# Channel attention ahead of two MLPs: warm-up products on a constant, last chunks and softmax by halves of the channels, weights folded in plain fp32

**Profile.** The page is one execution under the profiler, slowest core; times in us unless marked ns, Lnnn a source line. Parts: engine busy times, 40 slices in busy tenths (PEclk is TensorE's granted clock), DMA queues, the critical chain, the costliest instruction groups (busy, mean ns, idle before and its releaser), DMA issues.

```text
span 1032.7 us, 21187 instructions
## 1 busy us (share of the span) xinstructions
PE 1015.8 (98%) x8718; PEld 1010.7 (98%) x8718; DVE 954.4 (92%) x1061; ACT 806.6 (78%) x875; POOL 1.5 (0%) x14
## 2 busy tenths in 40 slices
PE   7989999999999999999999999999999999999997
PEld 7979999999999999999999999999999999999997
DVE  7989989999999999999888679999999999999997
ACT  7868778788788787887777667877878788788775
POOL 0000000000000000000000000000000000000000
PEclk9999999999999999999999999999999999999999
DMA  8820010330322303304145401101101101101000
GB/s 288 298 92 1 22 58 22 113 130 25 113 77 77 113 22 113 134 21 164 37 164 235 161 24 37 42 2 41 42 2 42 42 1 42 42 2 41 22 22 21
DMA packets 18285, 76.03 MB, mean 74 GB/s; under 512 B 1808, under 2 KB 5904, under 8 KB 16144
## 3 DMA queue, kind: packets, MB, share of 16 engines
q1 hardware_dynamic: 18192, 74.72, 20.6%
HBM read 47.71 MB, written 27.00 MB: 72 GB/s over the span
## 4 chain that ended last, share of the span: by engine, by line
PE 96%; DVE 1%; ACT 1%; issue 1%; DMA 0%; DVEq 0%; ACTq 0%
PE banks L1238 31%; PE banks L1241 30%; PE banks L1242 30%; PE banks L1254 2%; PE banks L1256 2%; PE banks L1258 1%; PE banks L1264 0%; DMA qk_raw<-qk 0%; ACT w1in_hi L431 0%; ACT g_hi L575 0%; ACT work L521 0%; DVE wr L856 0%; DVE qk_lo L767 0%; DVE h L893 0%; DVE g_lo L965 0%
## 5 line engine op out<-in xcount | busy, mean ns | idle before, releaser
L1241 PE MATMUL banks<-g_lo,w1out 128*128 128x256 f32 (+1 forms) x768 | 212.1, 276 | 0.0
L1238 PE MATMUL banks<-g_hi,w1out 128*128 128x256 f32 (+1 forms) x768 | 212.0, 276 | 0.0
L1242 PE MATMUL banks<-g_hi,w1out 128*128 128x256 f32 (+1 forms) x768 | 211.9, 276 | 0.0
L1238 PE MATMUL banks<-xf_hi,h1w 128*128 128x256 f32 (+1 forms) x672 | 187.3, 279 | 2.9 <-ACT banks L478 2.0
L1238 PE MATMUL banks<-g_hi,o2w 128*128 128x256 f32 (+1 forms) x672 | 185.5, 276 | 1.3 <-DVE g_lo L959 1.2
L1241 PE MATMUL banks<-xf_lo,h1w 128*128 128x256 f32 (+1 forms) x672 | 186.4, 277 | 0.0
L1242 PE MATMUL banks<-xf_hi,h1w 128*128 128x256 f32 (+1 forms) x672 | 186.3, 277 | 0.0
L1241 PE MATMUL banks<-xf_lo,h2w 128*128 128x256 f32 (+1 forms) x672 | 185.5, 276 | 0.0
L1241 PE MATMUL banks<-g_lo,o2w 128*128 128x256 f32 (+1 forms) x672 | 185.5, 276 | 0.0
L1242 PE MATMUL banks<-xf_hi,h2w 128*128 128x256 f32 (+1 forms) x672 | 185.5, 276 | 0.0
L1238 PE MATMUL banks<-xf_hi,h2w 128*128 128x256 f32 (+1 forms) x672 | 185.5, 276 | 0.0
(11 more groups left out here) (123 smaller groups left out, 2320.4 us busy)
## 6 DMA issues: line engine op xcount, KB each, us to landing
w_scr<-w_split SPq DMA_DIRECT2D x8, 1792.0 KB, 7.5
qk_raw<-qk SPq DMA_DIRECT2D x23, 512.0 KB, 4.5
h2w<-w_scr SPq DMA_DIRECT2D x4, 1792.0 KB, 7.9
o2w<-w_scr SPq DMA_DIRECT2D x4, 1792.0 KB, 7.9
form<-v_tiles SPq DMA_DIRECT2D x11, 512.0 KB, 3.5
x_scr<-xo SPq DMA_DIRECT2D x11, 512.0 KB, 2.6
form<-x_scr SPq DMA_DIRECT2D x11, 512.0 KB, 4.0
y_tiles<-xo SPq DMA_DIRECT2D x11, 512.0 KB, 5.0
```

The lines of the kernel that those rows point to most:

```text
L1238: nc.tensor.matmul(out, w_hi, m_hi, start=start, stop=False, skip_group_check=True)
L1241: nc.tensor.matmul(out, w_hi, m_lo, start=False, stop=False, skip_group_check=True)
L1242: return nc.tensor.matmul(out, w_lo, m_hi, start=False, stop=stop, skip_group_check=True)
```

**Starting point.**

| | before |
|---|---|
| median of 3 runs | 1035.37 us (1033.86 to 1035.8) |
| the profiled execution, its time | 1034.61 us |
| its span in the trace | 1032.7 us |
| TensorE busy | 1015.8 us (98%) |
| VectorE busy | 954.4 us (92%) |
| ScalarE busy | 806.6 us (78%) |
| first product on TensorE begins at | 6.85 us |
| mean granted clock of TensorE | 0.997 |

**Reference program.**

```python
def attn(q, k, v, tau):                       # 1 x 6016 x 256 each, fp32
    qn = q / (norm(q, axis=1) + 1e-6)         # norms over the 6016 tokens
    kn = k / (norm(k, axis=1) + 1e-6)
    s = kn.transpose(0, 2, 1) @ qn / tau      # 256 x 256, channel by channel
    a = exp(s - s.max(-1)); a /= a.sum(-1) + 1e-9
    return v @ a                              # 6016 x 256

x = attn(q, k, v, tau)
h = x @ w_in;  x = (h * cos(h)) @ w_out       # 256 -> 2048 -> 256
h = x @ w_in2; y = (h * sigmoid(h)) @ w_out2  # 256 -> 2048 -> 256
```

**Change tried.**

- TensorE first runs ten fp32 products of `ones` by `ones`, 128 columns each, into a bank that nobody reads. The first chunk is loaded, split and multiplied row by row.
- `w_in` is no longer split: it is loaded straight to `w1in` (fp32), behind the rows of q and k instead of among them. `eT` is kept in fp32 too, and a fold product is one fp32 matmul in the place of three fp32r ones. ScalarE and VectorE have four pieces fewer each to split; the four pieces of `w_out` are now numbered 0 to 3.
- The last three chunks are multiplied for the first half of k's channels first, then for the second, with the sums of q's squares between them. The diagonal, norm, scores, maximum and exponential go half by half; the scale of k goes into the exponential's `scale`, and tau goes with q's norm. ScalarE makes `q_diag`, and the first form of v is summed and split behind the softmax.
- There are 2 and 13 products that only keep TensorE running around `q_rows`, where there were 8 and 14.

```diff
-                for c in range(BODY):
+                sp.dma_start(qk_raw[:, 0, 0, :], qk_rows[:, 0, :]).then_inc(qk_landed[0], 16)
+                sp.dma_start(qk_raw[:, 0, 1, :], qk_rows[:, 1, :]).then_inc(row1_landed, 16)
+                for c in range(1, BODY):
                     load_chunk(c, c, CH, False)
-                load_piece(0)
                 with sp.Fori(1, LOOP_BODIES) as b:
                     for r in range(BODY):
                         load_chunk(b * BODY + r, r, CH, True)
-                load_piece(1)
                 for c in range(LOOP_BODIES * BODY, N_CHUNKS):
                     load_chunk(c, c % RING, chunk_rows(c), True)
                 sp.dma_start(tau_col[:, :], tau.broadcast_to([P, 1])).then_inc(tau_landed, 16)
+                load_w_in(0)
+                load_w_in(1)
                 load_form(0)
-                for m in range(2, 6):
-                    load_piece(m)
+                load_w_in(2)
+                load_w_in(3)
+                for m in range(PIECES):
+                    load_w_out(m)
                 load_form(1)
-                load_piece(6)
-                load_piece(7)
...
+                act.wait_ge(qk_landed[0], 16)
+                nc.scalar.activation(qk_hi[:, 0, 0, :], qk_raw[:, 0, 0, :], ACT.Copy).then_inc(row0_hi_ready, 1)
+                act.wait_ge(row1_landed, 16)
+                nc.scalar.activation(qk_hi[:, 0, 1, :], qk_raw[:, 0, 1, :], ACT.Copy).then_inc(qk_hi_ready, 1)
+                nc.scalar.activation(q_sq[:, 0, :, :], qk_raw[:, 0, :, P:P + C], ACT.Square).then_inc(sq_ready, 1)
+                for c in range(1, BODY):
                     split_chunk(c, c, CH, 1)
-                split_piece(0)
                 with act.Fori(1, LOOP_BODIES) as b:
                     for r in range(BODY):
                         split_chunk(b * BODY + r, r, CH, b + 1)
-                split_piece(1)
                 for c in range(LOOP_BODIES * BODY, N_CHUNKS):
                     split_chunk(c, c % RING, chunk_rows(c), c // RING + 1)
 
+                def copy_cross(k):
+                    q_cols = slice((1 - k) * P, (1 - k) * P + C)
+                    act.wait_ge(k_part, 2 * k + 1)
+                    nc.scalar.activation(s_cross[:, k, :], s_cross_ps[k][:, q_cols],
+                                         ACT.Copy).then_inc(s_cross_ready, 1)
+
+                def root_of_k(k):
+                    act.wait_ge(k_norm2_ready, k + 1)
+                    nc.scalar.activation(k_norm[:, k:k + 1], k_norm2[:, 0, k:k + 1], ACT.Sqrt).then_inc(k_norm_ready, 1)
+
+                def exponential(k):
+                    act.wait_ge(bias_ready, k + 1)
+                    nc.scalar.activation(e[:, k, :], scores[:, k, :], ACT.Exp, bias=bias[:, k:k + 1],
+                                         scale=k_scale[:, k:k + 1],
+                                         accum_out=row_sum[:, k:k + 1]).then_inc(exp_ready, 1)
+
+                def copy_eT(k):
+                    act.wait_ge(eT_ready, k + 1)
+                    nc.scalar.activation(eT[:, k, :], eT_ps[k], ACT.Copy).then_inc(eT_copied, 1)
+
+                copy_cross(0)
                 act.wait_ge(q_norm2_ready, 1)
                 nc.scalar.activation(q_norm[:, :], q_norm2_ps, ACT.Sqrt).then_inc(q_norm_ready, 1)
-                hi_of_form(0)
+                root_of_k(0)
+                act.wait_ge(q_scale_ready, 1)
+                act.wait_ge(ident_ready, 1)
                 for k in range(KC):
...
+                    nc.scalar.activation(q_diag[:, k, :], ident[:, :], ACT.Copy,
+                                         scale=q_scale[:, k:k + 1]).then_inc(q_diag_ready, 1)
+                copy_cross(1)
+                root_of_k(1)
+                exponential(0)
+                exponential(1)
+                copy_eT(0)
+                copy_eT(1)
...
-                split_piece(2)
-                split_piece(3)
-                split_piece(4)
+                hi_of_form(0)
+                split_piece(0)
                 move_low(0)
...
                 nc.vector.memset(sq_sum[:, :, :], 0.0).then_inc(acc_ready, 1)
-                for c in range(BODY):
+                dve.wait_ge(row0_hi_ready, 1)
+                nc.vector.tensor_tensor(qk_lo[:, 0, 0, :], qk_raw[:, 0, 0, :], qk_hi[:, 0, 0, :],
+                                        ALU.subtract).then_inc(row0_lo_ready, 1)
+                dve.wait_ge(qk_hi_ready, 1)
+                nc.vector.tensor_tensor(qk_lo[:, 0, 1, :], qk_raw[:, 0, 1, :], qk_hi[:, 0, 1, :],
+                                        ALU.subtract).then_inc(qk_lo_ready, 1)
+                add_squares(0, 0, CH)
+                for c in range(1, BODY):
                     split_chunk(c, c, CH)
-                split_piece(0)
                 with dve.Fori(1, LOOP_BODIES) as b:
                     for r in range(BODY):
                         split_chunk(b * BODY + r, r, CH)
-                split_piece(1)
-                for c in range(LOOP_BODIES * BODY, N_CHUNKS - 1):
+                for c in range(LOOP_BODIES * BODY, N_CHUNKS - 2):
                     split_chunk(c, c % RING, chunk_rows(c))
-                c = N_CHUNKS - 1
-                add_squares(c, c % RING, chunk_rows(c))
-                lo_of_chunk(c, c % RING, chunk_rows(c))
-
...
+                def squares_of_k(k):
                     k_cols = slice(k * C, k * C + P)
+                    dve.wait_ge(gram_ready, k + 1)
                     nc.vector.scalar_tensor_tensor(out=k_diag[:, 0, k, :], in0=s_cross_ps[k][:, k_cols], scalar=2.0,
-                                                   in1=ident[:, :], op0=ALU.mult, op1=ALU.mult).then_inc(k_step, 1)
...
+                                                   in1=ident[:, :], op0=ALU.mult, op1=ALU.mult,
+                                                   accum_out=k_norm2[:, 0, k:k + 1]).then_inc(k_part, 1)
+                    nc.vector.scalar_tensor_tensor(out=k_diag[:, 1, k, :], in0=s_hh[k][:, k_cols], scalar=1.0,
+                                                   in1=ident[:, :], op0=ALU.mult, op1=ALU.mult,
+                                                   accum_out=k_norm2[:, 1, k:k + 1]).then_inc(k_part, 1)
+
+                def norm2_of_k(k):
+                    dve.wait_ge(k_part, 2 * k + 2)
+                    nc.vector.tensor_tensor(k_norm2[:, 0, k:k + 1], k_norm2[:, 0, k:k + 1], k_norm2[:, 1, k:k + 1],
+                                            ALU.add).then_inc(k_norm2_ready, 1)
+
+                def raw_scores(k):
                     q_cols = slice((1 - k) * P, (1 - k) * P + C)
                     dve.wait_ge(s_cross_ready, k + 1)
                     nc.vector.tensor_tensor(s_raw[:, k, :], s_hh[k][:, q_cols], s_cross[:, k, :],
                                             ALU.add).then_inc(s_raw_ready, 1)
 
-                dve.wait_ge(k_norm_ready, 1)
+                def scale_of_k(k):
+                    dve.wait_ge(k_norm_ready, k + 1)
+                    nc.vector.tensor_scalar(k_norm[:, k:k + 1], k_norm[:, k:k + 1], 1e-6, None,
+                                            ALU.add).then_inc(k_step, 1)
+                    dve.wait_ge(k_step, k + 1)
+                    nc.vector.reciprocal(k_scale[:, k:k + 1], k_norm[:, k:k + 1]).then_inc(k_scale_ready, 1)
+
+                def scores_of(k):
+                    dve.wait_ge(q_rows_ready, 1)
+                    dve.wait_ge(s_raw_ready, k + 1)
+                    nc.vector.tensor_tensor(scores[:, k, :], s_raw[:, k, :], q_rows_ps,
+                                            ALU.mult).then_inc(scores_ready, 1)
+
+                def bias_of(k):
+                    dve.wait_ge(scores_ready, k + 1)
+                    nc.vector.reduce_max(neg_max[:, k:k + 1], scores[:, k, :], AX.X, negate=True).then_inc(max_ready, 1)
+                    dve.wait_ge(max_ready, k + 1)
+                    dve.wait_ge(k_scale_ready, k + 1)
+                    nc.vector.tensor_tensor(bias[:, k:k + 1], neg_max[:, k:k + 1], k_scale[:, k:k + 1],
+                                            ALU.mult).then_inc(bias_ready, 1)
+
+                dve.wait_ge(ident_ready, 1)
+                squares_of_k(0)
+                norm2_of_k(0)
+                raw_scores(0)
+                dve.wait_ge(q_norm_ready, 1)
                 dve.wait_ge(tau_landed, 16)
...
+                nc.vector.tensor_scalar(q_norm[:, :], q_norm[:, :], 1e-6, tau_col[:, 0:1], ALU.add,
+                                        ALU.mult).then_inc(q_step, 1)
+                dve.wait_ge(q_step, 1)
+                nc.vector.reciprocal(q_scale[:, :], q_norm[:, :]).then_inc(q_scale_ready, 1)
+                scale_of_k(0)
+                squares_of_k(1)
+                norm2_of_k(1)
+                scores_of(0)
+                bias_of(0)
+                raw_scores(1)
+                scores_of(1)
+                scale_of_k(1)
+                bias_of(1)
...
+                sums_of_form(0)
...
```

(161 more changed lines are left out.)

40 lines of the change are left out of this document (16 added, 24 removed).

**Effect.** The edit hardly moved the run time (-0.23%).

| | before | after |
|---|---|---|
| median | 1035.51 us (1033.54 to 1037.96) | 1033.34 us (1029.24 to 1036.34, and one disturbed run of 1278.66 at a mean granted clock of 0.753) |
| profiled execution, its time | 1034.61 us | 1034.94 us |
| its span | 1032.7 us | 1033.2 us |
| TensorE busy | 1015.8 us | 1021.1 us |
| VectorE busy | 954.4 us | 948.9 us |

The ratio is 0.9977, 95% interval 0.9967 to 0.9988: 2.2 us faster, where 6 were forecast. So the traces show where time goes, the medians how much it is.

The account below looks back on a forecast made before the run. First 90 us bound by TensorE's Gram products, then a serial VectorE and ScalarE chain, then TensorE: -3.2 - 2.4 + 2.8 - 2.0 - 1.6 is -6.4, half a microsecond taken off for returning waits: 1029.5 us, range 1026.8 to 1032.8.

Parts of the forecast that it names:

- The start by rows and warm: Gram products at the kernel's start: warm TensorE and starting on one row end the Gram part some 3.2 us earlier, near 51.3.
- The warm-up: First Gram products: constant starts TensorE near 1.1 us, only about 2 us of Gram work stays cold, 1.7 us gained.
- Starting on one row: First chunk of the Gram part: starting on one row brings the first product forward by about 1.5 us.
- The softmax: From 54.5 us to the first fold product: 4.5 us instead of 6.9, 2.4 us gained, fold at about 55.8.
- The folds: After the softmax: sixteen plain fp32 products of 512 columns at 0.86 us instead of 0.68 add 2.8 us of TensorE work.
- a wait of 2.0 us: At the folds: TensorE's wait for the vector chain disappears, as that loses two splits (2.35 us) for sums of about 1.3.
- a half clock of 1.6: At 75 to 80 us: the slow stretch after the wait, about 1.6 us lost, perhaps disappears with it.
- The strongest way to slower: Fp32 folds cost 2.8 us, chunk feed returns the early start, a wait brings longer slow stretch: 1037.5 us; slower 0.03.

**Why the forecast gain came out at a third.**

The forecast was 1029.5 us, with 1026.8 to 1032.8 as its range; 1033.34 us were measured, 2.2 us less than before instead of about 6. The main cause is the load of the first chunk by two transfers of one row each. With one transfer for the chunk and everything else of the change in place, the kernel took 1029.62 us, ratio 0.9948 (0.9935 to 0.9962), against 0.9977 (0.9967 to 0.9988) for the change as it is.

**The start by rows and warm was priced at 3.2 us of gain; the trace has a loss of 0.5.** This is the step that failed. It summed 1.7 us for warm products and 1.5 for starting on one row, and took the second chunk to come as before. With the first chunk in two transfers of one row, the trace has:

```profile
1.66 6.30 DMA qk_raw<-qk
7.96 0.02 issue
7.99 1.07 ACT qk_hi L430
```

These rows (start and duration in us) are of the changed kernel without its warm-up, which has the same loads; with the warm-up the second chunk landed at 7.98 us, before at 5.61. In all four kernels that load rows the second chunk landed at 7.6 to 8.0 us, in all five that load the whole chunk at 5.6 to 5.9. From 4 to 8 us the transfers moved 272 GB/s in the changed kernel and 383 with the single transfer. TensorE had used up the first chunk by 7.2 us, stood idle for 3.3 us and then ran 3.4 us at a granted clock of 0.50. The Gram part ended at 54.66 us before, at 55.18 in the changed kernel and at 52.07 with the single transfer, which is 2.6 us of the 3.2 forecast. Of the 3.1 us between these last two, about 1.6 are the half clock, which does not come in every execution: in the trace of the kernel with shortened folds, which has the same start, the chunk came as late and TensorE stood idle for 2.7 us, but no half clock followed, and the Gram part ended at 53.56 us.

The Trainium skill, in "Perfetto Trace Analysis", section "DMA Optimizations", says that transfers gain throughput when they are batched from 2 KB up to 4 or 8 KB, and also that splitting may let some of them start sooner. The trace agrees with the second: the first row landed at 3.45 us, 0.9 us sooner than the whole chunk before. Of the first it shows a part only: the two rows, in packets of 2 KB, were not slow themselves (both had landed by 4.15 us, the whole chunk at 4.37 before); it was the chunk behind them, in packets of 4 KB, that came 2.4 us later than before. In "TensorE: Matmul & The Clock Gate", Part 1, the Trainium skill names two clocks for TensorE, 1.2 and 2.4 GHz, and the traces agree: each of their records of the granted clock is 0.50 or 1.00 (0.67 over a stretch is a mean of the two).

**The warm-up was counted on its own, at 1.7 us.** The changed kernel without it took 1033.38 us, ratio 0.9984 (0.9975 to 0.9993) against 0.9977 with it, and the kernel before with it alone 1033.98 us, ratio 0.9993 (0.9984 to 1.0002). Neither shows a gain clear of noise. It counts where it lasts long enough and the chunks keep coming: with the first chunk whole the Gram part ended at 51.84 us with the warm-up and at 54.34 without, 2.5 us in the traces and 1.2 us in the medians (1030.23 and 1031.47), whose intervals overlap. Long enough is not certain with ten products: at half pace they take 4.6 us. In four of the six traced executions that had them the pace doubled at 4.0 to 5.9 us, that is during them or with the Gram products that followed without a gap; in the kernel before with them added, and in one other, they ended at 5.6 us still at half pace, and the Gram products ran at half pace until about 10 us.

That the feed was fast enough for a warm TensorE because w_in is loaded and split after the Gram part fits the traces: in the kernel before with the warm-up, TensorE waited 0.8 us for chunks later in the Gram part, with w_in still among them, and in the changed kernel for none behind the second. It was not tried alone, and with the single transfer there was again a wait of 0.2 us near the end.

**Starting on one row was priced at 1.5 us.** With the single transfer the first product came at 5.87 us, against 6.83 with the first chunk split and multiplied whole, but the Gram part ended at 52.07 and 51.84 us: the traces show no gain from it even where the second chunk was in time.

**The softmax was priced at 2.4 us; it gave 1.9.** From the last Gram product to the first fold were 6.8 us before (54.66 to 61.44) and 4.9 after (55.18 to 60.09). The forecast read its start at 54.5 us where the trace has 54.66. The mechanism was right, the size a little too large: both halves still end in one chain of VectorE and ScalarE, and the last score, maximum, bias and exponential come one after the other, from 57.76 to 59.69 us.

**The folds were priced at 2.8 us of added TensorE work, to be taken back by a wait of 2.0 us and a half clock of 1.6.** The net of -0.8 us came out at about -0.7 (the lead over before grew from 1.35 us at the first fold to 2.1 at the first split of g), but not by the mechanism forecast. The fp32 product took 0.88 us, where 0.86 was forecast from that of 256 columns. The Trainium skill, in "FP8 and Floating Point Precision", section "TensorE Precision Notes", gives four passes for true fp32; the trace agrees, with 0.88 us for 512 columns against 0.68 for three passes of fp32r. But the added work was not what counted. With the fold products cut by 2.8 us in all, 2.1 of them ahead of the first hidden product, this product came 11.92 us after the first fold, against 11.82 uncut: ScalarE and VectorE hold TensorE there. That chain did not get shorter by the two splits that it lost. It was 11.09 us before and 11.82 after, as the form's sums and splits now lie in it, and with them the load of the next form, which is issued when VectorE is done with the first form and lands after VectorE has waited 0.3 us for it:

```profile
61.50 1.33 ACT xf_hi L446
62.85 1.57 DVE xf_lo L839
64.44 3.59 DMA form<-v_tiles
68.09 0.57 issue
68.66 0.49 DVE wr L869
```

So the wait did not go because VectorE's chain got shorter, as forecast: the longer folds fill it. This has a use of its own: with 0.61 us of idle time the clock stayed up, with 2.00 us (before) and 2.59 us (folds cut short) it fell to a half for 3.4 us.

**The strongest way to slower was that the feed of chunks gives the early start back.** That is what happened, for a reason that it did not name, and it cost the gain of the start rather than all of the gain.

What stays open: why a chunk of 4 KB packets is slowed when two transfers of 2 KB packets run ahead of it. A part is plain: as third on the queue instead of second it was issued at 1.66 us instead of 1.19, 0.5 of the 2.4 us. In the changed kernel eleven of the sixteen parts of the second chunk had landed by 5.9 us, and the last four only at 7.7 to 8.0 us, while with one transfer all sixteen landed from 5.2 to 5.7 us. That the work by rows causes it is ruled out by the 1029.62 us; other sizes or another queue for the rows were not tried.

**What to carry to other kernels.**

An earlier first piece is worth only as much as the second piece allows: before cutting the first transfer, ask when the one behind it lands, and whether the engine has work until then. An idle stretch of TensorE can be paid twice, once as the wait and once more if the clock halves after it: at the start it did so behind 3.26 and 1.84 us, and not behind 2.73. So a warm-up needs an unbroken feed behind it, and enough products to be still running when the pace rises. Work added to an engine that waits at that place anyway is free, and can be worth more than the same time spent idle.

**What the runs showed of the hardware.**

**A clock column of 1.00 where nothing is recorded.** In the kernel before the first products ran at 0.32 us for 384 columns from 7.3 to 13.0 us, and the granted clock column reads 1.00 there. The trace's first record of the clock begins only at 13.0 us, where the pace doubles, and the table counts a stretch without a record as 1.00. In all nine traces the first record begins where the pace doubles, at 4.0 us in the earliest. So the pace at the start is read from the products' spacing, not from the clock column.

**A slower stretch that the clock does not show.** Products of 256 columns follow each other at 113 ns for most of a run, and at 118 in some stretches: from about 120 us on in six of the nine traces, and in that of the changed kernel again from about 600 us on. The table by stretches, of before and then of after:

```profile
130.00:160.00 30.00, 30.00 (x266) 30.00 (x265) 26.75 (x28) 21.78 (x23) 0.10 (x1) 1.00 0.14 45
```

```profile
130.00:160.00 30.00, 30.00 (x257) 30.00 (x256) 25.93 (x28) 21.16 (x22) 0.10 (x1) 1.00 0.10 32
```

257 products instead of 266 in the same 30 us, at a granted clock of 1.00. The lead of 2.1 us at 87 us shrank to about 1.0 there, and after 600 us by about another 1.5, which is how a kernel that is faster by its median has the longer span in its trace. Six of the nine traced executions lost 1.1 us in the first of these stretches, and three did not. The runs do not tell what causes it; differences of 1 to 2 us between single executions of one kernel should be expected from it.
